# Head of a sliding-window attention and feed-forward kernel: order of the sinks' low part, and where products of zeros stand

## What was changed

In a head slot with a quad's sinks, VectorE makes their low part right behind the maximum, and no longer behind the reciprocal and the spreading. The product of zeros ahead of a turn is made for units 9 to 13 and no longer for 14 and 15 (`early` is 16). Six products of zeros instead of five stand ahead of the first scores.

```diff
@@ turn, on TensorE
-                if 9 <= u < early:
+                if 9 <= u < early - 2:
                     keep_busy(1, turn_ps(u))
                 pe.wait_ge(norm_done, u + 1)
@@ start of TensorE's program
             pe.wait_ge(zeros_done, 1)
-            keep_busy(5, bank(att_ps, 2))
+            keep_busy(6, bank(att_ps, 2))
@@ slots, on VectorE
                         take(u)
                         maximum(u)
+                        if sinks_in_slot(u) is not None:
+                            low_sinks(sinks_in_slot(u))
                     if exped is not None:
                         invert(exped)
                     if turning is not None:
                         spread(turning)
-                    if u is not None and sinks_in_slot(u) is not None:
-                        low_sinks(sinks_in_slot(u))
```

## The program it belongs to

```
scores = q @ k.T / sqrt(64)
keep   = (key < 4) | ((query - key >= 0) & (query - key < 128))
a      = softmax(where(keep, scores, -1e9))
x      = a @ v                                   # -> 1536 tokens x 512
x      = (silu(x @ w_gate) * (x @ w_val)) @ w_out          # 512 -> 1536 -> 512
h      = x @ w_in                                          # 512 -> 2048
out    = (max(h, 0) + alpha * min(h, 0)) @ w_out2          # 2048 -> 512
```

## The kernel as it stood

| | us |
|---|---|
| time, median of 3 runs | 631.77 (631.73 to 631.78) |
| time of the profiled execution | 631.86 |
| its span | 630.1 |
| TensorE products, busy in the span | 621.0 (99%) |
| VectorE, busy | 407.6 (65%) |
| ScalarE, busy | 244.5 (39%) |
| GpSimd, busy | 452.6 (72%) |
| chain that ended last: share of TensorE | 95% |
| granted TensorE clock, 1.0 is full | 1.0 |

### One profiled run, no edit

How to read it: one execution, slowest core, us unless ns; L and a number is a source line. 1 busy time by engine, 2 the same in 40 slices (tenths; PEclk the granted TensorE clock), 3 DMA queues, 4 the chain that set the end, 5 groups by cost and what they waited for, 6 DMA issues and landing times.

```text
span 630.1 us, 9372 instructions
## 1 busy us (share of the span) xinstructions
PE 621.0 (99%) x3069; PEld 488.6 (78%) x3069; DVE 407.6 (65%) x693; ACT 244.5 (39%) x589; POOL 452.6 (72%) x596
## 2 busy tenths in 40 slices
PE   8999999999999999999999999999999999999997
PEld 4567777777777888888888888888888888888886
DVE  5854657557485956474747474898787567756474
ACT  5645653644545532121203130445544324442150
POOL 4778888877688999998989573799999987810000
PEclk9999999999999999999999999999999999999999
DMA  8173432411222112221212321100222222000004
GB/s 292 37 218 120 147 103 89 135 51 52 83 68 84 34 35 69 65 67 35 68 33 68 100 85 50 51 2 17 68 67 68 69 67 85 17 1 0 2 17 184
DMA packets 29007, 45.67 MB, mean 72 GB/s; under 512 B 2880, under 2 KB 8768, under 8 KB 28960
## 3 DMA queue, kind: packets, MB, share of 16 engines
q1 hardware_dynamic: 28672, 44.81, 22.7%
q10 hardware_dynamic: 288, 0.26, 0.1%
HBM read 41.92 MB, written 3.15 MB: 72 GB/s over the span
## 4 chain that ended last, share of the span: by engine, by line
PE 95%; DVE 2%; ACT 1%; issue 1%; DVEq 0%; ACTq 0%
PE ffn_ps L2036 29%; PE att_ps L2011 24%; PE ffn_ps L1951 15%; PE att_ps L2036 8%; PE ffn_ps L2011 7%; PE att_ps L1894 3%; PE att_ps L1853 3%; PE att_ps L1870 2%; PE att_ps L1951 1%; PE att_ps L1906 1%; PE att_ps L2043 1%; ACT scratch L2082 1%; PE att_ps L1847 0%; PE ffn_ps L1853 0%; ACT L2082 0%
## 5 line engine op out<-in xcount | busy, mean ns | idle before, releaser
L1714 POOL TENSOR_TENSOR w_lo<-raw_weights,w_hi 128x512 fp32r<-128x512 f32 (+1 forms) x126 | 155.2, 1231 | 10.1
L1713 POOL CAST w_hi<-raw_weights 128x512 fp32r<-128x512 f32 (+1 forms) x126 | 80.2, 637 | 29.8 <-PE ffn_ps L2036 17.2
L2399 DVE TENSOR_TENSOR scratch<-ffn_ps,scratch 128x512 f32<-128x512 f32 x108 | 74.0, 687 | 34.8 <-PE ffn_ps L2036 34.2
L1742 POOL TENSOR_TENSOR w_lo<-part_sum,w_hi 128x256 fp32r<-128x256 f32 x80 | 59.7, 746 | 6.4
L1951 PE MATMUL ffn_ps<-x_hi,w_hi 128*128 128x512 f32 x152 | 61.7, 406 | 0.1
L1951 PE MATMUL ffn_ps<-x_hi,w_lo 128*128 128x512 f32 x152 | 59.5, 391 | 0.0
L1951 PE MATMUL ffn_ps<-x_lo,w_hi 128*128 128x512 f32 x152 | 58.8, 390 | 0.0
L1794 POOL TENSOR_TENSOR scratch<-scratch,inv 128x264 f32<-128x264 f32 (+1 forms) x48 | 30.4, 634 | 31.3 <-DVE inv L2270 31.1
L2036 PE MATMUL ffn_ps<-h_hi,w_hi 128*128 128x512 f32 x130 | 51.7, 398 | 0.0
L2036 PE MATMUL ffn_ps<-h_hi,w_lo 128*128 128x512 f32 x130 | 50.8, 390 | 0.0
L2036 PE MATMUL ffn_ps<-h_lo,w_hi 128*128 128x512 f32 x130 | 50.7, 390 | 0.0
(11 more groups left out here) (210 smaller groups left out, 1577.8 us busy)
## 6 DMA issues: line engine op xcount, KB each, us to landing
raw_weights<-pieces SPq DMA_DIRECT2D x122, 256.0 KB, 2.7
k_sb<-kt SPq DMA_DIRECT2D x12, 264.0 KB, 3.3
out<-scratch SPq DMA_DIRECT2D x12, 256.0 KB, 2.1
q_sb<-qt SPq DMA_DIRECT2D x11, 256.0 KB, 3.4
v_sb<-vt SPq DMA_DIRECT2D x10, 256.0 KB, 3.5
v_sb<-vt SPq DMA_DIRECT2D x1, 512.0 KB, 6.3
scratch<-vs SPq DMA_DIRECT2D x1, 384.0 KB, 7.0
q_sb<-qt ACTq DMA_DIRECT2D x2, 128.0 KB, 2.9
```

Of the source, the lines that this page charges most:

```text
L1713: chain(pool.tensor_copy(hi, raw[:, r % n_raw, at]))
L1714: last = pool.tensor_tensor(lo, raw[:, r % n_raw, at], hi.bitcast(F32), ALU.subtract)
L1742: pool.tensor_tensor(lo, s, hi.bitcast(F32), ALU.subtract).then_inc(split_done, 1)
L2399: ins = dve.tensor_tensor(to, back_ps(key), total, ALU.add)
```

## Timing with the edit

Run time stayed within half a per cent, down by 0.21%.

| | before | after |
|---|---|---|
| median of 20 executions each, us | 632.00 (631.48 to 633.40) | 630.75 (630.25 to 631.48) |
| ratio | | 0.9979, 95% interval 0.9972 to 0.9986 |
| profiled execution, us | 631.86 | 630.49 |
| its span, us | 630.1 | 628.8 |
| first feed-forward product (L1951) starts at, us | 39.80 | 38.27 |

A forecast was written before the change was run, and what follows sets the result against it. TensorE was taken to bound the kernel, with the head able to change: 1.95 us from low part and removed products, less 0.2 us for the sixth, net 1.75 us, cut to 1.4 us; predicted 630.4 us, range 629.5 to 631.9.

The forecast's parts named there:

- TensorE bounds the kernel, and time won in the head is time won at the end: Whole run: TensorE hardly waits from about 40 us on; leaving the head earlier shortens the run by as much.
- The low part, counted at 0.3, 0.6 and 0.45 us: Three turns in the head: low part behind the maximum shortens TensorE's waits, gaining 0.3, 0.6 and 0.45 us.
- The two products of zeros in the last turns, counted at 0.6 us: Last two turns: removal saves up to 0.47 us each, the second perhaps already hidden; 0.6 us counted for both.
- The sixth product ahead of the first scores, counted as a loss of 0.2 us: Start of head: delays the first scores by about 0.4 us, with only 0.2 us left by the third unit.
- 0.35 us taken off for engines that do not move along: End of head: some of the 1.75 us lost where ScalarE or GpSimd's weight splits lag, so 1.4 us forecast.
- The way to the other side, a fall of the clock at the end of the head: First feed-forward products at half speed, 3 us becoming 6 us: net loss 1.3 us, 633 us; slower by over 0.2%: 0.09.

## Looking back

### Why the prediction came out right in its time, through terms that cancel

The main cause of the 1.25 us: the first feed-forward product comes 1.13 us sooner after the fifth unit's scores, 27.48 us instead of 28.60 us. In traces of the single edits the low part behind the maximum gives 0.59 us of it, and the two products of zeros left out give 0.54 us. With both but without the sixth product ahead of the first scores it was 27.47 us and the time 630.60 us. This stretch hardly moves by itself: in three traces in which it holds no edit it was 28.60, 28.61 and 28.61 us. The 0.12 us between 1.13 and 1.25 us lie within the noise of the times, whose interval is a gain of 0.9 to 1.8 us.

The low part matters at three places, in the slots in which the turn of a unit has to wait until VectorE has made the low part of a quad's sinks. Value products are the products of the turned probabilities with the values, one step behind the turn.

- **TensorE bounds the kernel, and time won in the head is time won at the end: right.** From 38 us on TensorE waits 0.4 and 0.2 us for ScalarE in both traces. Its first feed-forward product came 1.53 us earlier and its last product 1.38 us earlier.
- **The low part, counted at 0.3, 0.6 and 0.45 us: too much, by more than half.** Measured 0.04, 0.36 and 0.18 us. The wait for the low part shrank from 0.52, 0.88 and 1.11 us to nothing, 0.21 and 0.41 us, and another ended last in its place: the value products behind the turn need the spreading. The prediction let this bound the first gain only, and it took the spreading to come 0.28 us later. At the first place it came 0.55 us later (17.85 us before; 17.99 us after, with 0.41 us added for the earlier start), since reciprocal and spreading no longer start while the operation ahead still runs: low part at 17.48, reciprocal at 17.79, spreading at 17.99 us, where before the reciprocal began at 17.78 us within the maximum (17.43 us, 0.43 us long) and the spreading 0.07 us behind it. At the second place the value products waited 0.23 us for the spreading too. At the third the prediction missed a wait altogether: the value products of unit 12 write a tile that VectorE must have read first, to make the low part of an x quad (the attention's result for a quad), and TensorE idled 0.47 us for it.
- **The two products of zeros in the last turns, counted at 0.6 us: right in size, by a wrong working.** Measured 0.54 us. The prediction took up to 0.47 us for each, the time that one lasts in the records, and the second as partly hidden behind the probabilities. But a turn begins 0.28 and 0.34 us behind the start of its product of zeros, and TensorE waited for nothing ahead of either: each was worth about 0.3 us, and none was hidden.
- **The sixth product ahead of the first scores, counted as a loss of 0.2 us: not seen, and not ruled out.** Alone it gave a ratio of 0.9998 (0.9989 to 1.0007), which is 0.7 us less to 0.4 us more. In four of the eight traces TensorE waits 0.28 to 0.37 us for ScalarE ahead of the third scores, so there a later start up to that much would be hidden. The prediction read 0.5 us for a product of the first batch and 0.36 us for one of the second at one clock of 1.00; the products at the start come about 0.43 us apart, and later ones 0.23 us.
- **0.35 us taken off for engines that do not move along: not seen.** The 0.59 and 0.54 us of the single edits add up to the 1.13 us of both.
- **The forecast of 1.4 us met 1.25 us through terms that cancel, and that is in part luck.** The low part brought 0.77 us less than counted; the two losses that were not seen make 0.55 us.
- **The way to the other side, a fall of the clock at the end of the head: real, but in none of the 20 executions of this kernel.** With the products of the last two turns left out alone, the granted clock fell to 0.50 from 36.9 to 43.7 us in the traced execution, and that execution took 633.91 us. Against the trace of the same kernel at full clock the head lost 1.0 us more (29.06 instead of 28.06 us), and from the first feed-forward product to the last product of all 1.7 us (588.52 instead of 586.82 us). Four of its twenty executions showed a mean clock of 0.994 or 0.995, all near 633.9 us. The kernel before fell too: 2 of its 59 executions whose clock is known showed 0.995 and took 634.45 and 634.22 us, and a third showed 0.997 (632.80 us). So the two products of zeros did not prevent a fall, and these counts leave open how much they help. In the 39 executions with the low part moved, with or without the other edits, the mean clock was never under 0.999. TensorE is busier there ahead of where the clock fell: 4.56 and 4.12 us in the stretches 25 to 30 and 30 to 35 us, where it is 4.12 and 3.89 us in the trace with the fall. But the trace of the kernel before has 4.12 and 3.89 us as well, and kept its clock. That the move keeps the clock up was not tried by itself and stays an inference.

One reading of the two traces misled at first. The batch of zeros behind the second scores took 2.17 us before and 1.65 us after, and that looked like an effect of the sixth product. A second trace of the unchanged kernel before showed 1.65 us. The Trainium skill (TensorE: Matmul & The Clock Gate, section "What's actually happening") says that the moment at which TensorE gets its full clock moves from run to run for one and the same kernel. The traces here agree: the third scores, which follow that batch, start at 8.15 and 7.71 us in two traces of the kernel before, and at 7.88 and 8.47 us in two of the kernel without the last two products of zeros.

### What to carry to other kernels

When an operation is moved ahead to end a wait, price every wait of what comes behind it too: the operations it overtakes come later by its duration plus the overlap they lose, and tiles that are shared in turn bring waits of their own. What a product costs that TensorE issues back to back is the time until the next one starts, and not the time that its record lasts. Effects of half a microsecond are read from stretches between two instructions of the trace, and a difference in the first microseconds calls for a second trace of the same kernel. Where products of zeros are taken out, look at the mean clock of many executions, of the unchanged kernel too: it may fall in some of them already.

### What the runs showed of the hardware that was not expected

- The record of the granted clock says 1.00 from the start, while the first products of zeros come about 0.43 us apart (five take 2.50 us and six 2.93 us) and the feed-forward ones later 0.23 us apart. When the clock fell later, the record showed 0.50 and the products were 0.43 us apart. So by their spacing the first products ran at 1.2 GHz, half speed, with no sign in that column.
- The clock fell in a kernel where TensorE's longest single idle time in the head, after its first product, was 1.11 us, and where it was busy 3.89 of the 5 us from 30 to 35 us. The same kernel kept its clock in most other executions, and the kernel before, with the same two figures, in all but a few.
- From the first feed-forward product to the last product it takes 586.74 to 587.02 us in the seven traces at full clock, with no relation to the edits. A single pair of traces tells nothing of effects under 0.3 us at the end.
